# Fused attention and two expert layers on one core: split first transfers of queries and keys, and attention steps issued two at a time from unit 86 on

### What is the reference?

```python
# attention: B, H, S, D = 4, 8, 576, 64; causal by blocks of 64
scores = scale * np.matmul(q, k.transpose(0, 1, 3, 2))
scores = np.where(block_i >= block_j, scores, -1e9)
attn = np.exp(scores - scores.max(-1)); attn /= attn.sum(-1) + 1e-9
o = np.matmul(attn, v)                       # -> x of 2304 tokens x 512
h = x @ w_in                                 # 512 -> 2048
x = np.maximum(0.01 * h, h) @ w_out          # 2048 -> 512
# then tokens with x @ w_skip > 0 go to one of 8 experts by argmax(x @ w_gate):
x[t] += gate * (np.maximum(x[t] @ w1[e], 0) @ w2[e])
```

### Which lines change?

Queries and keys of pair 0 come in two transfers each, columns 0 to 255 and the rest, with two scalings; the third group of scores waits for the second. From unit 86 on the loops of TensorE, ScalarE and VectorE go by two steps: both scores, the first half of the hidden groups, both transposes, the products with v, the other half of the hidden groups. A hidden group is no longer split over two steps there. The preparation of the heads (`head_step`) is shifted by a step from unit 86, and transposing the inverse sums waits for the copy of the first half of the output too.

```diff
+SOONER = 2 * P
+DOUBLE = 86
-                s = 122 + 22 * (n - 6 * FC) // (2 * (TWO_BANKS - 3 * FC))
+                s = 122 + 22 * (g - 3 * FC) // (TWO_BANKS - 3 * FC)
+def groups_at(s):
+    groups = filled_at(s) + filled_at(s + 1)
+    return groups[:len(groups) // 2], groups[len(groups) // 2:]
+def head_step(s):
+    return divmod(s, UNITS) if s < DOUBLE else divmod(s - 1, UNITS) if s > DOUBLE else (N_PAIRS, 0)
+        def load_sooner(e, sb_, x):
+            e.dma_start(sb_[:, 0:SOONER], pair_in(x, 0)[:, 0:SOONER]).then_inc(s_sooner, 16)
+            e.dma_start(sb_[:, SOONER:S], pair_in(x, 0)[:, SOONER:S]).then_inc(s_qk[0], 16)
# ScalarE
-            load_k(e, 0)
+            load_sooner(e, k_sb[0], k_t)
+            for s in range(DOUBLE, STEPS, 2):
+                before, behind = groups_at(s)
+                for g in before:
+                    copy_hidden(g)
+                if s + 1 < N_UNITS and behind_tail(s + 1) and s > DOUBLE:
+                    exponential(s + 1)
+                if s + 2 < N_UNITS:
+                    exponential(s + 2)
+                for u in (s - 2, s - 1):
+                    if u < N_UNITS and u % UNITS in by_act(u // UNITS):
+                        copy_turned(u)
+                if s + 3 < N_UNITS and not behind_tail(s + 3):
+                    exponential(s + 3)
+                between(s + 2)
+                between(s + 3)
+                for g in behind:
+                    copy_hidden(g)
# VectorE
-            scale_q(0)
+            scale_sooner()          # columns 0:256 of pair 0
+            for s in range(DOUBLE + 2):
+                maximum(s)
+                if s == 1:
+                    scale_rest()    # columns 256:576
...
+            for s in range(DOUBLE, STEPS, 2):
+                for u in (s + 2, s + 3):
+                    if u < N_UNITS:
+                        maximum(u)
+                for u in (s - 2, s - 1):
+                    if u < N_UNITS and u % UNITS not in by_act(u // UNITS):
+                        copy_turned(u)
...
# TensorE
+            for s in range(DOUBLE, STEPS, 2):
+                for u in (s + 2, s + 3):
+                    if u < N_UNITS:
+                        scores(u)
+                before, behind = groups_at(s)
+                for g in before:
+                    for part in range(2):
+                        hidden(g, part)
+                for u in (s - 2, s - 1):
+                    if u < N_UNITS:
+                        transposes(u)
+                products_with_v(s)
+                products_with_v(s + 1)
+                for g in behind:
+                    for part in range(2):
+                        hidden(g, part)
+                for u in (s, s + 1):
+                    p, i = divmod(u, UNITS)
+                    if i == 1 and 1 <= p <= N_PAIRS:
+                        turn_inverse(p - 1)
# turn_inverse
-                if p < ROW_PAIRS:
+                if p < ROW_PAIRS or UNITS * (p + 1) + 1 >= DOUBLE:
                     e.wait_ge(s_of, 2 * p + 1)
```

More of the change, by code:

```diff
@@ L114, in fill_steps @@
         for part in range(2):
-            n = 2 * g + part
             if g < FC:
-                s = 50 + 34 * n // (2 * FC)
+                s = 50 + 34 * (2 * g + part) // (2 * FC)
             elif g < 3 * FC:
-                s = 86 + 34 * (g - FC) // (2 * FC)
+                s = DOUBLE + 34 * (g - FC) // (2 * FC)
             elif g < TWO_BANKS:
-                s = 122 + 22 * (n - 6 * FC) // (2 * (TWO_BANKS - 3 * FC))
+                s = 122 + 22 * (g - 3 * FC) // (TWO_BANKS - 3 * FC)
             else:
@@ L367, in build @@
         s_v = [sem(f"s_v{i}") for i in range(2)]
+        s_sooner = sem("s_sooner")
         s_q = sem("s_q")
@@ L678, in load_expert @@
                 e.dma_start(dst, src).then_inc(loaded, 16)
-            load_q(e, 0)
+            load_sooner(e, q_sb[0], q_t)
             load_q(e, 1)
@@ L685, in _ @@
                 p, i = divmod(s, UNITS)
+                hp, hi = head_step(s)
                 if p < N_PAIRS:
@@ L696, in _ @@
                         load_head(e, 2 * p + 3)
-                    if i == 3 and ROW_PAIRS <= p + 1 < N_PAIRS:
-                        copy_k(2 * p + 2)
+                    if hi == 3 and ROW_PAIRS <= hp + 1 < N_PAIRS:
+                        copy_k(2 * hp + 2)
                     if i == 6 and p + 1 < N_PAIRS:
@@ L702, in _ @@
                         load_head(e, 2 * p + 4)
-                    if i == 7 and ROW_PAIRS <= p + 1 < N_PAIRS:
-                        copy_k(2 * p + 3)
+                    if hi == 7 and ROW_PAIRS <= hp + 1 < N_PAIRS:
+                        copy_k(2 * hp + 3)
                 if i == 3 and 1 <= p <= N_PAIRS:
@@ L836, in _ @@
                 p, i = divmod(s, UNITS)
[L837 to L841, removed]
+                hp, hi = head_step(s)
+                if ROW_PAIRS <= hp + 1 < N_PAIRS:
+                    if hi == 3:
+                        low_k(2 * hp + 2)
+                    if hi == 7:
+                        low_k(2 * hp + 3)
                 if i == 7 and 1 <= p <= N_PAIRS:
@@ L978, in exponential @@
                              accum_out=row_sum[p % 2][:, sum_column(u):sum_column(u) + 1]).then_inc(s_exp, 1)
+                if i == UNITS - 1:
+                    add_epsilon(p)
             def high_w_in(f):
@@ L1020, in copy_turned, with between @@
                     e.activation(dst, src, ACT.Copy).then_inc(s_pta, 1)
-            load_k(e, 0)
+            load_sooner(e, k_sb[0], k_t)
             load_v(e, 0)
-            for s in range(STEPS):
+            def between(s):
                 p, i = divmod(s, UNITS)
[L1026 to L1036, removed]
+                hp, hi = head_step(s)
+                if ROW_PAIRS <= hp + 1 < N_PAIRS:
+                    if hi == (4 if s < DOUBLE else 3):
+                        high_q(2 * hp + 2)
+                    if hi == 7:
+                        high_q(2 * hp + 3)
                 if i == (2 if p < ROW_PAIRS else 0) and 2 <= p <= N_PAIRS + 1:
@@ L1041, in _, with behind_tail @@
                     high_w_in(f)
[L1042 to L1045, removed]
+            for s in range(DOUBLE + 2):
+                if s >= 3 and s - 3 < DOUBLE - 2 and (s - 3) % UNITS in by_act((s - 3) // UNITS):
+                    copy_turned(s - 3)
+                if s <= DOUBLE:
+                    for g in filled_at(s - 1):
+                        copy_hidden(g)
+                exponential(s)
+                between(s)
+            def behind_tail(u):
+                return (u - P_RING) % UNITS == TAIL
+            for s in range(DOUBLE, STEPS, 2):
[14 more added lines that the diff above has]
+                for g in behind:
+                    copy_hidden(g)
             e.wait_ge(s_h, N_ATT_HID)
@@ L1115, in _, with scale_sooner, scale_rest @@
         def _(e):
+            def scale_sooner():
+                e.wait_ge(s_sooner, 32)
+                e.tensor_scalar(q_sb[0][:, 0:SOONER], q_sb[0][:, 0:SOONER], D ** -0.5, None, ALU.mult).then_inc(s_q, 1)
+            def scale_rest():
+                e.wait_ge(s_qk[0], 32)
+                e.tensor_scalar(q_sb[0][:, SOONER:S], q_sb[0][:, SOONER:S], D ** -0.5, None, ALU.mult).then_inc(s_q, 1)
             def scale_q(p):
@@ L1181, in low_g, with between @@
                                 g_hi[j % G_RING][:, :, :].bitcast(F32), ALU.subtract).then_inc(s_glo, 1)
-            scale_q(0)
-            for s in range(STEPS):
+            def between(s):
                 p, i = divmod(s, UNITS)
[L1186 to L1189, removed]
+                hp, hi = head_step(s)
                 if i == 4 and p + 1 < ROW_PAIRS:
                     scale_q(p + 1)
[L1192 to L1201, removed]
-                    invert(p - 1)
-                if i == 2 and 1 <= p <= N_PAIRS:
+                if ROW_PAIRS <= hp + 1 < N_PAIRS:
+                    if hi == 3:
+                        high_k(2 * hp + 2)
+                    if hi == 5:
+                        low_q(2 * hp + 2)
+                    if hi == 7:
+                        high_k(2 * hp + 3)
+                if hi == 0 and ROW_PAIRS <= hp < N_PAIRS:
+                    low_q(2 * hp + 1)
+                if i == (0 if s < DOUBLE else 1) and 1 <= p <= N_PAIRS:
+                    invert(p - 1)
+            scale_sooner()
+            for s in range(DOUBLE + 2):
+                maximum(s)
+                if s == 1:
+                    scale_rest()
+                if s >= 3 and s - 3 < DOUBLE - 2 and (s - 3) % UNITS not in by_act((s - 3) // UNITS):
+                    copy_turned(s - 3)
+                between(s)
+                p, i = divmod(s, UNITS)
+                if i == 2 and p >= 1:
                     copy_inverse(p - 1)
@@ L1206, in _ @@
                     copy_o(*o_at(s))
+            for s in range(DOUBLE, STEPS, 2):
[7 more added lines that the diff above has]
+                    p, i = divmod(u, UNITS)
```

(25 more changed lines are left out.)

### What does the profiler show before the change?

One profiled execution on the slowest core, in us unless ns is written; L12 is line 12 of the kernel. 1 busy time (PEld: TensorE's weight loads), 2 busy tenths in 40 slices (PEclk: granted clock), 3 DMA queues, 4 the chain that ended last, 5 costly groups with the idle time before them and its releaser, 6 DMA issues.

```text
span 780.9 us, 13538 instructions
## 1 busy us (share of the span) xinstructions
PE 760.4 (97%) x4738; PEld 644.6 (83%) x4738; DVE 368.5 (47%) x771; ACT 303.1 (39%) x711; POOL 149.6 (19%) x193
## 2 busy tenths in 40 slices
PE   7999999999999998999999999999999999999997
PEld 3556888898888887999988888888878779898996
DVE  5776555533333563023355446556464342444644
ACT  4567664544344553234332322222221131333533
POOL 3226664322122231100020000000000031222222
PEclk9999999999999999999999999999999999999999
DMA  4335777544544531466665655656552048777740
GB/s 126 100 120 169 209 206 214 161 116 131 143 113 130 163 102 55 114 198 172 183 183 177 197 156 170 188 152 180 160 171 68 30 128 254 230 240 234 228 157 4
DMA packets 97671, 121.68 MB, mean 156 GB/s; under 512 B 14226, under 2 KB 60578, under 8 KB 97608
## 3 DMA queue, kind: packets, MB, share of 16 engines
q1 hardware_dynamic: 94776, 116.50, 51.2%
q0 software_dynamic: 2080, 3.77, 1.5%
q10 hardware_dynamic: 752, 0.59, 0.2%
HBM read 89.35 MB, written 31.57 MB: 155 GB/s over the span
## 4 chain that ended last, share of the span: by engine, by line
PE 91%; ACT 2%; SPq 2%; issue 2%; DMA 2%; DVE 1%; POOL 0%; POOLq 0%; DVEq 0%; ACTq 0%
PE ps_hid L1755 10%; PE ps_h L1535 9%; PE ps_x L1588 9%; PE ps_x L1590 8%; PE ps_x L1589 8%; PE ps_h L1537 8%; PE ps_h L1536 8%; PE ps_o L1517 5%; PE ps_t L1491 4%; PE ps_y L1767 3%; PE ps_y L1768 3%; PE ps_y L1766 3%; PE ps_s L1478 2%; PE ps_s L1442 1%; PE ps_s L1479 1%
## 5 line engine op out<-in xcount | busy, mean ns | idle before, releaser
L1535 PE MATMUL ps_h<-xh,win_h 128*128 128x384 f32 x384 | 136.4, 355 | 3.3 <-ACT act L989 2.4
L1537 PE MATMUL ps_h<-xh,win_l 128*128 128x384 f32 x384 | 128.9, 336 | 0.0
L1536 PE MATMUL ps_h<-xl,win_h 128*128 128x384 f32 x384 | 128.8, 335 | 0.0
L1588 PE MATMUL ps_x<-wout_h,g_hi 128*128 128x512 f32 x288 | 114.6, 398 | 0.0
L1590 PE MATMUL ps_x<-wout_h,g_lo 128*128 128x512 f32 x288 | 112.4, 390 | 0.0
L1589 PE MATMUL ps_x<-wout_l,g_hi 128*128 128x512 f32 x288 | 112.2, 389 | 0.0
L989 ACT ACTIVATE act<-ps_h 128x384 f32<-128x384 f32 x96 | 47.1, 491 | 154.8 <-PE ps_h L1537 153.4
L977 ACT ACTIVATE prob<-ps_s,neg_max 128x128 f32<-128x128 f32 (+3 forms) x144 | 78.8, 549 | 26.8 <-DVE neg_max L1140 26.1
L1146 DVE COPY pt<-ps_t 128x384 f32<-128x384 f32 (+4 forms) x113 | 48.4, 437 | 80.2 <-PE ps_t L1491 79.9
L1140 DVE TENSOR_REDUCE neg_max<-ps_s 128x1 f32<-128x128 f32 (+3 forms) x144 | 71.8, 504 | 28.2 <-PE ps_s L1445 15.0
L1755 PEld LDWEIGHTS ps_hid<-rows_t,w_sb 128*128 128x128 f32 x704 | 80.2, 192 | 1.7 <-issue 0.8
(11 more groups left out here) (185 smaller groups left out, 1064.0 us busy)
## 6 DMA issues: line engine op xcount, KB each, us to landing
w_sb<-in_w SPq DMA_DIRECT2D x64, 512.0 KB, 5.1
hidden<-act SPq DMA_DIRECT2D x96, 192.0 KB, 2.3
g_raw<-hidden SPq DMA_DIRECT2D x72, 256.0 KB, 4.3
k_raw<-in_k_t SPq DMA_DIRECT2D x40, 144.0 KB, 3.0
x2rows<-x SPq DMA_DIRECT2D x18, 256.0 KB, 2.4
out<-x SPq DMA_DIRECT2D x18, 256.0 KB, 2.8
w_stage<-in_w_in SPq DMA_DIRECT2D x16, 256.0 KB, 3.1
w_stage<-in_w_out SPq DMA_DIRECT2D x16, 256.0 KB, 2.9
```

Of the source, the lines that this page charges most:

```text
L1535: e.matmul(dst, win_h[:, f, kc, :], xh[slot][:, kc, :], start=kc == 0, stop=False)
L1536: e.matmul(dst, win_h[:, f, kc, :], xl[slot][:, kc, :], start=False, stop=False)
L1537: last = e.matmul(dst, win_l[:, f, kc, :], xh[slot][:, kc, :], start=False, stop=kc == KC - 1)
L1588: e.matmul(dst, hi, wout_h[:, f, :], start=f == 0, stop=False)
```

### How fast was the old version?

| what | before |
| --- | --- |
| median time, 3 runs | 782.49 us (782.21 to 782.75) |
| profiled execution | 782.64 us, its span 780.9 us |
| TensorE matmuls busy | 760.4 us (97%) |
| VectorE, ScalarE, GpSimd busy | 368.5, 303.1, 149.6 us |
| TensorE clock granted, mean | 0.999 |

### What was predicted before the run?

TensorE was taken to bound the attention stage, through lost matmul spacing and few waits. Trips 3, waits 3 less 1 added, and start 1 made 6 us less: 776.5 us, range 772 to 781.5.

### Did it help?

New time over old: 0.9967, so close to no change.

| what | before | after |
| --- | --- | --- |
| median time, 8 runs each | 782.33 us (781.69 to 782.76) | 779.47 us (779.02 to 781.49) |
| ratio after / before | | 0.9967, 95% interval 0.9958 to 0.9976 |
| profiled span | 780.9 us | 777.9 us |
| TensorE waits for the first scores' queries | 5.5 us | 4.1 us |

The change saves 2.9 us between the medians; by the ratio of the runs the gain is 0.33%. The direction was forecast, but 6 us had been named, and the time lies inside the forecast range only in its upper half.

The account below looks back on a forecast made before the run.

Parts of the forecast that it names:

- The start: First scores' wait of 5.5 us: scaling 256 columns in about 0.4 us, transfer landing some 0.6 us sooner; about 1 us saved.
- Fewer trips between F32R and F32: Attention from unit 86: two steps share one round trip, 29 trips fewer at about 0.1 us each, about 3 us saved.
- Waits: TensorE's 6.5 us of attention waits: 3 us removed, 1 us added by the hidden copy and the inverse's transpose.
- The strongest opposing case: ScalarE copies rear hidden groups late, the single bank holds TensorE at most of 29 double steps; about 788 us; slower 0.12.
- The later stages: Behind attention: arithmetic unchanged and TensorE kept busy, so the gain should reach the end, 776.5 us.

### Why was the prediction wrong in its size?

The measured gain is 2.9 us between the medians, where 6 were forecast. Its main causes are the earlier start, about 1.2 to 1.4 us, and 1.5 to 1.7 us from the last part of the attention stage, behind unit 120, where the new order leaves ScalarE time to empty the single hidden bank before the next hidden group comes. From the scores of unit 86 to those of unit 120, where most of the gain had been expected, the time is unchanged: 107.39 us before, 107.38 after.

**The start: right, a little small.** Forecast was 1 us, from a shorter scaling and an earlier landing. The scaling fell from 0.81 to 0.39 us as forecast, the keys landed 0.98 us sooner rather than 0.6. With the split transfers alone the kernel took 781.10 us beside 782.91, and hidden group 64 started 1.2 us sooner in its trace.

**Fewer trips between F32R and F32: the step that failed, 3 us.** A trip is a change from F32R matmuls to F32 ones and back. The prediction took the spacing of 0.28 us between the first two hidden matmuls behind transposes, against 0.17 elsewhere, as a price of 0.1 us for coming back from F32, and multiplied it by 29 trips. A trip costs nothing that counts: with 104 extra transposes placed in 26 places or in 13, the same stretch took 65.694 and 65.606 us, 7 ns a trip, by which 29 trips are worth 0.2 us. The first hidden matmul behind a transpose is recorded 0.03 us after it, closer than transposes (0.11) or hidden matmuls (0.17) follow each other, and the two spacings together, 0.29 us, are what a transpose (0.11) and a hidden matmul (0.17) take anyway. One spacing was read where the sum of both had to be.

**Waits: about right in sum, but not for the wait that decided.** Forecast was 2 us net: 3 removed, 1 added. TensorE's waits in the waits view, the start's aside, did fall by 1.8 us (2.5 + 2.4 + 0.9 + 0.7 before, 2.1 + 0.8 + 0.7 + 0.6 + 0.5 after). But those rows hide most of what the single hidden bank cost. This is one hidden group following another in the kernel before, from the timeline of all engines:

```profile
244.19 0.33 PE L1537 MATMUL ps_h<-xh,win_l 128*128 128x384 f32 x1
...
244.56 0.49 ACT L989 ACTIVATE act<-ps_h 128x384 f32<-128x384 f32 x1 [2.07 <-PE ps_h L1537]
244.65 0.27 PE L1491 MATMUL ps_t<-ident,prob 128*128 128x128 f32 x1
...
245.10 0.19 PEld L1535 LDWEIGHTS ps_h<-xh,win_h 128*128 128x128 f32 x1 [0.42 <-ACT act L989]
245.10 0.44 PE L1535 MATMUL ps_h<-xh,win_h 128*128 128x384 f32 x1 [0.19 <-ACT act L989]
...
245.38 0.34 PE L1536 MATMUL ps_h<-xl,win_h 128*128 128x384 f32 x1
```

The last matmul of a group starts at 244.19 and ends at 244.52, ScalarE copies from 244.56 to 245.05, and the next group starts at 245.10, 0.91 us behind 244.19. Of the hidden groups 17 to 56, 22 start at 0.91 or 0.92 us behind the last matmul of the group before, and none sooner: that distance is a floor. The row says 0.19 us idle, since the matmul before is drawn with its pipeline; yet the transpose ahead began at 244.65, so 0.45 us stand where 0.03 would do, and the weight load was idle for 0.42. Added up over the 22 groups, each pair of spacings against the smallest pair behind the same kind of work, the bank cost some 6.5 us before, an estimate from the trace, where the waits rows count 2.4. With ScalarE's copy cut to 32 columns (0.20 us for 0.49) the floor fell to 0.62 us and the stretch from hidden group 16 to 64 from 175.8 to 169.6 us. By the same estimate 4.8 of these 6.2 us are the bank's (6.5 to 1.7 over the same 22 groups); 0.9 are shorter waits for exponentials, which ScalarE reached sooner.

The changed kernel shows the same floor both ahead of a rear group, behind transposes, and ahead of a front group, behind scores:

```profile
228.46 0.34 PE L1617 MATMUL ps_h<-xh,win_l 128*128 128x384 f32 x1
...
228.83 0.49 ACT L1013 ACTIVATE act<-ps_h 128x384 f32<-128x384 f32 x1 [2.99 <-PE ps_h L1617]
...
229.38 0.19 PEld L1615 LDWEIGHTS ps_h<-xh,win_h 128*128 128x128 f32 x1 [0.49 <-ACT act L1013]
229.38 0.44 PE L1615 MATMUL ps_h<-xh,win_h 128*128 128x384 f32 x1 [0.25 <-ACT act L1013]
...
231.42 0.33 PE L1617 MATMUL ps_h<-xh,win_l 128*128 128x384 f32 x1
...
231.79 0.49 ACT L1013 ACTIVATE act<-ps_h 128x384 f32<-128x384 f32 x1 [0.76 <-PE ps_h L1617]
...
232.33 0.19 PEld L1615 LDWEIGHTS ps_h<-xh,win_h 128*128 128x128 f32 x1 [0.31 <-ACT act L1013]
232.33 0.44 PE L1615 MATMUL ps_h<-xh,win_h 128*128 128x384 f32 x1
```

229.38 - 228.46 = 0.92 and 232.33 - 231.42 = 0.91. The doubled order has as many groups and the same scores and transposes to put between them as before; it only sorts them, scores ahead of the front group, transposes ahead of the rear one. 14 of the 31 groups 17 to 47 still stand at the floor, for 17 before, and the estimate of what the bank costs there, with the two late copies, is 5.5 us for 5.1. So from unit 86 to unit 120 the bank gave nothing back. The rows have one wait of 0.8 us for an exponential there before and none after; the bank's 0.4 us use up half of that, and where the rest goes stays open. From unit 120 on a double step has one hidden group at most. Before, such a group was split over two steps, and often only one step's work lay between its last matmul and the next group:

```profile
269.36 0.33 PE L1537 MATMUL ps_h<-xh,win_l 128*128 128x384 f32 x1
269.53 0.33 PE L1478 MATMUL ps_s<-k_st,q_hi 128*128 128x384 f32 x1
...
269.88 0.49 PE L1491 MATMUL ps_t<-ident,prob 128*128 128x128 f32 x3
270.27 0.44 PE L1535 MATMUL ps_h<-xh,win_h 128*128 128x384 f32 x1
```

After, the same two groups lie 2.65 us apart, with two steps' work between them:

```profile
267.21 0.33 PE L1617 MATMUL ps_h<-xh,win_l 128*128 128x384 f32 x1
267.38 0.33 PE L1558 MATMUL ps_s<-k_st,q_hi 128*128 128x384 f32 x1
...
268.20 0.93 PE L1571 MATMUL ps_t<-ident,prob 128*128 128x128 f32 x7
269.05 0.87 PE L1597 MATMUL ps_o<-pt,v_sb 128*64 128x256 f32 x8
269.86 0.44 PE L1615 MATMUL ps_h<-xh,win_h 128*128 128x384 f32 x1
```

None of the groups 48 to 56 stands at the floor now, where five did before at an estimated 1.5 us, and the stretch shortens by 1.7 us; the other waits there fell from 2.4 to 1.8 us by the waits view. Whether leaving these groups whole, with single steps, would have won as much was not tried. The strongest opposing case had ScalarE come late to a rear group, behind its exponentials, and the bank then hold TensorE at most of the 29 double steps. That is a small part: in both places where the changed kernel stands at the floor above, and for all but three of the 41 copies of groups 16 to 56, the copy starts 0.04 us after the group's last matmul has ended. Two of the three start 0.38 us after it and hold the next front group 0.33 us beyond the floor each; the third holds nothing.

With the short copy in both kernels the doubled steps were even 0.9 us slower than the single ones from unit 86 to hidden group 64. So what they save by fewer waits for exponentials is used up by what they add. Behind unit 120 that is in part the waits of 0.7, 0.6 and 0.5 us for turned probabilities, the output's copy and the inverse sums. Ahead of it, where 0.4 of the 0.9 us arise, lie the two late copies. Which of these weighs most was not tried.

The Trainium skill, page "Perfetto Trace Analysis", section "Matmuls", says that independent groups of matmuls should rotate through different PSUM banks, so that emptying one overlaps the next group. The trace agrees: behind group 57, where two banks alternate, hidden group follows hidden group after 0.17 us, the spacing within a group, against 0.91 at the least with one bank. The page "VectorE: DVE Perf Modes" of the Trainium skill, section "The TRN2 errata — SBUF-src ops pay a fixed extra latency per instruction", gives ScalarE 172 cycles and one for each column at 1.2 GHz for a copy out of PSUM, by which an estimate is 0.46 us for 384 columns and 0.17 for 32; the traces have 0.49 and 0.20.

**The later stages: right.** The forecast had the gain of the attention stage reach the end. The gain at hidden group 64, the first behind that stage, is 3.01 us, and at the end of the span 2.98.

### What carries over to other kernels?

Where one engine's work goes through a single PSUM bank, take the distance from the last matmul of one group to the first of the next, for all groups, and look for a floor: equal distances (here 0.91 us) mean a bound buffer, even where the waits view shows little idle time. Sorting the same work in another order didn't help here while the work between two uses stayed under the floor (107.39 and 107.38 us); more work between two uses did (1.7 us behind unit 120), and so did a shorter copy. A second bank is the other way to try; in this stretch no run had one. And read a price from spacings over the whole sequence, from a matmul ahead of a switch to one well behind it, never from the one spacing that looks long.

### What did the runs show of the hardware?

- Going from F32R matmuls to F32 transposes and back cost 7 ns a trip (65.694 and 65.606 us for 26 and 13 trips).
- Profile rows of a hidden matmul behind a transpose mislead in pairs: spacings of 0.03 us and then 0.26 us for work of 0.11 and 0.17.
- One round of a single bank cost 0.91 us with a copy of 0.49 us and 0.62 us with a copy of 0.20 us: some 0.42 us, the last matmul's own 0.33 among it, lie outside the copy.
- A transfer of 256 of 576 columns with the same number of partitions landed 0.98 us sooner, at 2.9 us after its issue instead of 3.9.
